# A gated attention, convolution and MLP chain on one core: weights split beside the first window, decay counted from the chunk's end

## Chip, core and metric

One NeuronCore of a Trainium2 chip runs the whole program in one launch. The metric is the device time of one execution in microseconds (us); less is better. The kernel before took 770.61 us (median of three runs).

## What is computed

```python
# attention: q, k, v, alpha are (B=4, H=8, S=768, D=48); alpha lies between 0.8 and 1.0
for t in range(S):
    state = alpha[:, :, t, :, None] * state + np.einsum('bhd,bhe->bhde', k[:, :, t], v[:, :, t])
    y[:, :, t] = np.einsum('bhd,bhde->bhe', q[:, :, t], state)
x = y.transpose(0, 2, 1, 3).reshape(B, S, 384)
# gated convolution: F1 = 1024
h = np.maximum(x @ w_in, 0.0)
conv = sum of conv_w[k] * h shifted by k - 1 tokens, k = 0, 1, 2
x = (h * sigmoid(conv)) @ w_out
# MLP with residual: F2 = 1536
xn = (x - mean) / sqrt(var + 1e-6) * g_ln
out = x + np.maximum(xn @ w_ch1, 0.0) @ w_ch2
```

All of it is float32. The large products use the engine's faster fp32r type: each operand is split into a high part (rounded) and a low part (what is left), and a product is three matmuls, high by high, high by low and low by high.

## The kernel before

**Attention by chunks.** The tokens of one batch are taken in six chunks of 128. For a chunk `u`, TensorE turns the rows of alpha (`a`), of q and k (`qk`); VectorE scans the products of alpha along the chunk (`decay`, the scan of step `a`, L529), divides to get its reciprocal (`inv`, four pieces of 128 columns, L542), and makes `q_hat` = q times decay and `k_hat` = k times the reciprocal (L548, L550). TensorE makes the scores (`sc`), turns `k_hat` (`kt`), sums what the state and the chunk give (`out`), and makes the chunk's update of the state (`upd`). ACT copies scores and keys, POOL masks the scores (L375). VectorE adds the update to the state and multiplies it with the decay at the chunk's last token (`new_state`, L503 and L509, two diagonal blocks each). Step `x` splits the chunk's output into `xt_hi` (ACT) and `xt_lo` (VectorE, L557). The next `qk` but one waits for that `x` and for the state, since both use the same PSUM banks.

**Windows.** Half a batch, 384 tokens, is a window. In its first stage, for each of eight tiles of F1, `hid` is nine matmuls (three for each of three blocks of 128 rows), then ACT copies h and scales it by the middle tap (L445, L449), VectorE adds the two other taps (L565), ACT takes the sigmoid (L453), VectorE multiplies (L571) and rounds to `g_hi` (L577), POOL subtracts to `g_lo` (L380), and `proj` is nine matmuls into three PSUM banks. `hid`, `gate` and `proj` are staggered: `gate` of a tile comes behind `hid` of the next, `proj` three tiles behind `hid`. Then `row` and `norm` do the normalisation, and twelve tiles of F2 go through `z` and `proj2`. The steps of three chunks to come are laid between these by the table `beside` in `window` (chunks A, Bc, Cc): a step stands behind the item that is its key, on every engine.

**Order.** Every engine runs the same plan, a list of steps; each step does on its engine what concerns it, in that order, and semaphores hold the engines together. `FIRST` (from `lead_in`) is run once, then a hardware loop over the first three batches runs the two windows `STEADY`, then `LAST` does the last batch. The lead-in prepares chunks 0 to 4 of the first batch (the fifth up to its scores) and makes all weights: 22 pieces of 512 or 768 columns are loaded by DMAs of the ACT queue into six slots, ACT rounds a piece to its high part (L415), and VectorE (w_in and w_ch1, L492) or POOL (w_out and w_ch2, L365) subtracts to the low part. The slots share their memory with `h`, `cv` and the output rows of the windows, so all pieces must be over (`staging_over`) before POOL clears the borders of `h` (L390, L391) and TensorE starts `hid`.

## Time and profile before

| what | us |
|---|---|
| median of the three runs (769.77, 770.61, 776.35) | 770.61 |
| the profiled execution, its own time | 774.16 |
| its span, first to last instruction | 772.3 |
| TensorE busy (89% of the span) | 686.0 |
| VectorE busy (56%) | 430.9 |
| ScalarE busy (31%) | 238.8 |
| GpSimd busy (18%) | 137.9 |

The page is one execution. Rows name engines PE (TensorE matmuls), DVE (VectorE), ACT (ScalarE), POOL (GpSimd), a line of the kernel and the tiles it writes and reads, as `out<-in`; the name `scratch` stands for slots, `h`, `cv` and output rows alike. "Idle before" is the engine's idle time ahead of an instruction, with what ended it. The granted clock is given as a share of the full 2.4 GHz: 0.50 is 1.2 GHz. A window of the time axis is given in us from the first instruction.

### The profile page before, as it was taken

What the parts mean: (1) busy time and instruction counts of PE and PEld (TensorE: products, weight loads), DVE (VectorE), ACT (ScalarE), POOL (GpSimd) and SP (SyncE); (2) the same over time, 40 slices, a digit from 0 to 9 for tenths busy, and PEclk for the clock granted to TensorE, in tenths of its full rate; (3) what the DMA queues carried; (4) which work ended last, traced back from release to release, by engine and by line L of the source; (5) the groups of instructions that cost most, each with busy time, mean ns of one, the idle gap of its engine ahead of it and who ended that gap; (6) DMA issues with size and microseconds to landing.
All of it is one profiled execution on the core that took longest, in us unless ns stands there. A gap on an engine that the chain in (4) does not pass through costs nothing.

```text
span 772.3 us, 13488 instructions
## 1 busy us (share of the span) xinstructions
PE 686.0 (89%) x5113; PEld 643.0 (83%) x5113; DVE 430.9 (56%) x829; ACT 238.8 (31%) x457; POOL 137.9 (18%) x208
## 2 busy tenths in 40 slices
PE   5677889998998969998899888999799997998698
PEld 4567879987898959997799877998699986998597
DVE  6896953377642874449643585338754395116411
ACT  2454421252213522144211632225321442124111
POOL 2552310023000230013100131002300122003200
PEclk9888999999999999999999999999999999999799
DMA  7881102202202112022021110120220200000000
GB/s 190 219 238 22 31 1 42 42 31 42 42 1 63 21 31 42 1 72 42 1 42 32 53 31 7 36 57 16 42 42 1 73 1 1 1 31 0 1 1 31
DMA packets 108129, 32.29 MB, mean 42 GB/s; under 512 B 100879, under 2 KB 106538, under 8 KB 108074
## 3 DMA queue, kind: packets, MB, share of 16 engines
q1 hardware_dynamic: 99840, 18.88, 12.3%
q10 hardware_dynamic: 8234, 12.60, 4.9%
q8 instruction: 44, 0.72, 0.4%
q14 instruction: 11, 0.09, 0.0%
HBM read 26.75 MB, written 4.72 MB: 41 GB/s over the span
## 4 chain that ended last, share of the span: by engine, by line
issue 56%; PE 21%; DVE 9%; POOL 9%; ACT 2%; DMA 1%; POOLq 0%; ACTq 0%; SPq 0%; DVEq 0%
POOL g_lo L380 6%; PE bank L630 3%; PE bank L632 3%; PE bank L631 3%; PE bank L620 3%; PE bank L622 3%; PE bank L621 3%; DVE scratch L565 1%; DMA q_in<-in_q_dram 1%; DVE k_hat L542 1%; POOL rstd L385 1%; DVE scratch L571 1%; PE bank L673 1%; DVE state L509 1%; DVE decay L529 1%
## 5 line engine op out<-in xcount | busy, mean ns | idle before, releaser
L600 DVE SCALAR_TENSOR_TENSOR g_lo<-bank,g_hi 128x384 fp32r<-128x384 f32 x96 | 53.0, 552 | 179.1 <-ACT g_hi L460 179.1
L460 ACT ACTIVATE g_hi<-bank 128x384 fp32r<-128x384 f32 x96 | 47.1, 491 | 256.2 <-PE bank L622 256.2
L565 DVE SCALAR_TENSOR_TENSOR scratch<-scratch,small_t 128x384 f32<-128x384 f32 x128 | 79.2, 622 | 82.3 <-ACT scratch L449 78.6
L380 POOL TENSOR_TENSOR g_lo<-scratch,g_hi 128x384 fp32r<-128x384 f32 x64 | 66.4, 1038 | 226.0 <-DVE g_hi L577 226.0
L620 PE MATMUL bank<-xn_hi,w_ch_hi 128*128 128x384 f32 x288 | 102.2, 355 | 4.5 <-DVE xn_lo L605 4.5
L630 PE MATMUL bank<-w_ch_hi,g_hi 128*128 128x384 f32 x288 | 99.2, 345 | 0.9 <-DVE g_lo L600 0.9
L622 PE MATMUL bank<-xn_hi,w_ch_lo 128*128 128x384 f32 x288 | 99.8, 346 | 0.0
L621 PE MATMUL bank<-xn_lo,w_ch_hi 128*128 128x384 f32 x288 | 99.5, 345 | 0.0
L632 PE MATMUL bank<-w_ch_lo,g_hi 128*128 128x384 f32 x288 | 97.3, 338 | 0.0
L631 PE MATMUL bank<-w_ch_hi,g_lo 128*128 128x384 f32 x288 | 97.2, 337 | 0.0
L630 PE MATMUL bank<-w_out_hi,g_hi 128*128 128x384 f32 x192 | 68.3, 356 | 25.3 <-POOL g_lo L380 25.0
L542 DVE RECIPROCAL k_hat<-decay 128x128 f32<-128x128 f32 x96 | 84.5, 920 | 1.8 <-PE bank L682 1.8
L620 PE MATMUL bank<-xt_hi,w_in_hi 128*128 128x386 f32 x192 | 69.3, 361 | 10.4 <-POOL scratch L391 6.0
L373 POOL TENSOR_TENSOR tick<-half 128x1 f32<-128x1 f32 x48 | 10.4, 217 | 341.3 <-ACT sc L430 341.3
L621 PE MATMUL bank<-xt_lo,w_in_hi 128*128 128x386 f32 x192 | 67.1, 349 | 0.0
L622 PE MATMUL bank<-xt_hi,w_in_lo 128*128 128x386 f32 x192 | 67.0, 349 | 0.0
L630 PEld LDWEIGHTS bank<-w_out_hi,g_hi 128*128 128x128 f32 x192 | 36.0, 188 | 35.1 <-POOL g_lo L380 35.0
L631 PE MATMUL bank<-w_out_hi,g_lo 128*128 128x384 f32 x192 | 64.9, 338 | 0.0
L632 PE MATMUL bank<-w_out_lo,g_hi 128*128 128x384 f32 x192 | 64.8, 337 | 0.0
L620 PEld LDWEIGHTS bank<-xn_hi,w_ch_hi 128*128 128x128 f32 x288 | 56.0, 194 | 6.2 <-DVE xn_lo L605 5.9
L445 ACT ACTIVATE scratch<-bank 128x385 f32<-128x385 f32 x64 | 31.4, 491 | 90.7 <-DVE scratch L571 78.6
L630 PEld LDWEIGHTS bank<-w_ch_hi,g_hi 128*128 128x128 f32 x288 | 54.3, 188 | 3.0 <-DVE g_lo L600 2.4
(78 smaller groups left out, 1211.9 us busy)
## 6 DMA issues: line engine op xcount, KB each, us to landing
a_in<-in_alpha_dram SPq DMA_DIRECT2D x24, 192.0 KB, 3.4
k_in<-in_k_dram SPq DMA_DIRECT2D x24, 192.0 KB, 2.6
q_in<-in_q_dram SPq DMA_DIRECT2D x24, 192.0 KB, 3.3
v_in<-in_v_dram SPq DMA_DIRECT2D x24, 192.0 KB, 3.2
scratch<-in_moe_w_ch_dram ACTq DMA_DIRECT2D x12, 384.0 KB, 3.9
out_dram<-scratch ACTq DMA_DIRECT2D x24, 192.0 KB, 1.9
scratch<-in_moe_w_in_dram ACTq DMA_DIRECT2D x24, 64.0 KB, 3.2
scratch<-in_moe_w_out_dram ACTq DMA_DIRECT2D x4, 384.0 KB, 4.9
```

Source lines behind the costliest of these rows:

```text
L380: nc.gpsimd.tensor_tensor(g_lo[:, n % LAG, :], cv[:, n % LAG, :], g_hi[:, n % LAG, :].bitcast(F32), ALU.subtract).then_inc(glo_done, 1)
L445: nc.scalar.activation(h[:, n % 2, 1:W + 2], ps_h[n % 2][:, w:w + W + 1], ACT.Relu).then_inc(h_copied, 1)
L460: nc.scalar.activation(g_hi[:, n % LAG, :], ps_h[n % 2][:, 0:W], ACT.Relu).then_inc(zhi_done, 1)
L542: nc.vector.reciprocal(k_hat[:, cols], decay[u % 2][:, cols]).then_inc(inv_done, 1)
L565: nc.vector.scalar_tensor_tensor(out=cv[:, n % LAG, :], in0=h[:, n % 2, w + tap:w + tap + W], scalar=taps[:, tap, n:n + 1], in1=cv[:, n % ...
L600: nc.vector.scalar_tensor_tensor(out=g_lo[:, n % LAG, :], in0=ps_h[n % 2][:, 0:W], scalar=0.0, in1=g_hi[:, n % LAG, :].bitcast(F32), op0=A ...
L620: pe.matmul(dst, hi[:, wcols], x_hi, start=first, stop=False)
L621: pe.matmul(dst, hi[:, wcols], x_lo, start=False, stop=False)
L622: return pe.matmul(dst, lo[:, wcols], x_hi, start=False, stop=last)
L630: pe.matmul(dst, g_hi[:, slot, t], hi[:, wcols], start=first, stop=False, skip_group_check=True)
L631: pe.matmul(dst, g_lo[:, slot, t], hi[:, wcols], start=False, stop=False, skip_group_check=True)
L632: ins = pe.matmul(dst, g_hi[:, slot, t], lo[:, wcols], start=False, stop=last, skip_group_check=True)
```

## The change

**Weights.** Ten pieces (w_in by columns, then w_out) stay in the lead-in, and POOL makes all their low parts. The twelve of w_ch1 (low parts by VectorE) and w_ch2 (by POOL) are made in the first window, one behind each of `gate` 0 to 7 and `z` 0 to 3. There are four slots, in memory of their own, save that the output rows and the slots share it. TensorE waits in the first window for the pieces that a tile needs (`weights_made`). The borders of `h` are cleared at the program's start.

**Lead-in.** It prepares chunks 0 to 3; chunk 4's `qk`, `sc` and `kt` move into the first window, behind `hid` 0 and 1, and chunk 4's later steps come a tile later there. The first window (`FRESH`) and the second are written out ahead of the loop, which then runs two rounds, not three.

**Decay.** VectorE scans alpha from the chunk's end backward into `after` (the product of what follows a token), takes the reciprocal of four columns (`whole`, one number per row and head pair: one over the product of the whole chunk) and scans forward from that into `since` (step `fwd`). `q_hat` is q times `since`, `k_hat` is k times `after`; no key is divided. `new_state` becomes `add_update`, which only adds. The state is multiplied by the chunk's whole product ahead of the chunk that uses it (step `carry`, one product over 128 rows and 384 columns).

```diff
-    NI = 4
-    NSLOT = 6
+    NSLOT = 4
...
-    LOW_BY_POOL = ("w_out", "w_ch2")
...
+    LOW_BY_POOL = ("w_in", "w_out", "w_ch2")
...
+    def add_columns(name, c, parts, first_of, tiles):
+        for f in range(c * tiles // parts, (c + 1) * tiles // parts):
+            needs[first_of, f] = list(range(len(pieces), len(pieces) + CT)) if f == c * tiles // parts else []
+        pieces.extend(column_piece(name, t, c, parts) for t in range(CT))
+
+    def add_rows(name, t, first_of):
+        needs[first_of, t * PER] = [len(pieces)]
+        pieces.append(row_piece(name, t))
+
+    for c in range(2):
+        add_columns("w_in", c, 2, "hid", FT1)
+    for t in range(FT1 // PER):
+        add_rows("w_out", t, "proj")
+    EARLY = len(pieces)
+    for c in range(2):
+        add_columns("w_ch1", c, 2, "z", FT2)
+        for t in range(c * FT2 // PER // 2, (c + 1) * FT2 // PER // 2):
+            add_rows("w_ch2", t, "proj2")
     NPIECE = len(pieces)
...
-        plan = [("a", 0)] + [("inv", (0, i)) for i in range(NI)] + [("qk", 0), ("small", 0), ("a", 1)]
-        left = [("piece", i) for i in range(NPIECE)]
+        plan = [("a", 0), ("fwd", 0), ("qk", 0), ("small", 0), ("a", 1), ("fwd", 1)]
+        left = [("piece", i) for i in range(EARLY)]
 
         def some_pieces(count):
             plan.extend(left[:count])
@@ -91,18 +101,16 @@
         for u in range(n):
             plan += [("sc", u), ("kt", u)]
             if u + 1 < n:
-                plan += [("inv", (u + 1, i)) for i in range(NI)] + [("qk", u + 1)]
-                some_pieces(2)
-                plan += [("out", u), ("upd", u)]
-            if u + 2 < n:
-                plan.append(("a", u + 2))
+                plan.append(("qk", u + 1))
+            some_pieces(2)
+            plan += [("out", u), ("upd", u), ("carry", u + 1)]
+            if u + 2 <= n:
+                plan += [("a", u + 2), ("fwd", u + 2)]
             some_pieces(1)
-            if u + 1 < n:
-                plan.append(("x", u))
-            some_pieces(2)
+            plan.append(("x", u))
...
-                  ("hid", 3): [("x", prev)],
-                  ("gate", 3): [("inv", (A, 0))],
-                  ("proj", 2): [("inv", (A, 1)), ("inv", (A, 2))],
-                  ("proj", 3): [("inv", (A, 3))],
+                  ("hid", 3): [("x", prev), ("carry", A)],
+                  ("proj", 2): [("fwd", A)],
-                  ("proj2", 0): [("inv", (Bc, 0))],
-                  ("z", 2): [("inv", (Bc, 1)), ("inv", (Bc, 2)), ("inv", (Bc, 3))],
+                  ("proj2", 0): [("carry", Bc)],
+                  ("z", 2): [("fwd", Bc)],
-                  ("z", 7): [("x", Bc), ("inv", (Cc, 0))],
-                  ("proj2", 6): [("inv", (Cc, 1)), ("inv", (Cc, 2))],
-                  ("proj2", 9): [("inv", (Cc, 3))],
+                  ("z", 7): [("x", Bc), ("carry", Cc)],
+                  ("proj2", 6): [("fwd", Cc)],
+        if fresh:
+
+            beside |= {("hid", 0): [("qk", prev)],
+                       ("hid", 1): [("sc", prev), ("kt", prev)],
+                       ("gate", 0): [],
+                       ("gate", 1): [("out", prev), ("upd", prev)],
+                       ("gate", 2): [("a", A)],
+                       ("hid", 3): [],
+                       ("gate", 3): [("x", prev), ("carry", A)]}
+            late = iter(range(EARLY, NPIECE))
+            for key in [("gate", f) for f in range(FT1)] + [("z", f) for f in range(NPIECE - EARLY - FT1)]:
+                beside[key] = beside.get(key, []) + [("piece", next(late))]
...
-    FIRST = lead_in(AHEAD + 1)
+    FIRST = lead_in(AHEAD)
+    FRESH = window(AHEAD, 2 * NCH, fresh=True)
...
+        def weights_made(engine, stage_name, f):
+
+            for i in needs.get((stage_name, f), ()):
+                engine.wait_ge(s_wlo[i % NSLOT], i // NSLOT + 1)
...
+            def carry(it, w, u):
+                if u % NCH > 0:
+
+                    dve.wait_ge(update_done, updates_before(it, u))
+                    dve.wait_ge(after_done, chunks(it, u + 1))
+                    nc.vector.tensor_tensor(state[:, :, :], state[:, :, :], after[u % 2][:, :, 0:1].broadcast_to([P, NP, 2 * D]),
+                                            ALU.mult).then_inc(state_done, 1)
...
                         dve.wait_ge(a_turned, chunks(it, n + 1))
                         if n >= 2:
 
+                            dve.wait_ge(state_done, updates_before(it, n - 2))
+                            dve.wait_ge(hats_done, chunks(it, n - 1))
+                        for p in range(NP):
+                            ins = nc.vector.tensor_tensor_scan(out=after[n % 2][:, p, P - 1::-1][:, 0:P], data0=banks(w, n)[0][:, p * P:(p + 1) * P][:, ::-1],
+                                                               data1=ident[:, :], initial=1.0, op0=ALU.mult, op1=ALU.bypass)
+                        ins.then_inc(after_done, 1)
+                    elif what == "fwd":
+
+                        dve.wait_ge(after_done, chunks(it, n + 1))
+                        nc.vector.reciprocal(whole[:, :], after[n % 2][:, :, 0]).then_inc(whole_done, 1)
+                        dve.wait_ge(whole_done, chunks(it, n + 1))
+                        if n >= 1:
+                            dve.wait_ge(q_scaled, chunks(it, n))
                         for p in range(NP):
                             cols = slice(p * P, (p + 1) * P)
+                            ins = nc.vector.tensor_tensor_scan(out=since[:, cols], data0=banks(w, n)[0][:, cols], data1=ident[:, :],
+                                                               initial=whole[:, p:p + 1], op0=ALU.mult, op1=ALU.bypass)
                         ins.then_inc(decay_done, 1)
                     elif what == "qk":
                         dve.wait_ge(qk_turned, chunks(it, n + 1))
+                        dve.wait_ge(decay_done, chunks(it, n + 1))
                         if n >= 2:
 
                             dve.wait_ge(y_done, chunks(it, n - 1))
+                        nc.vector.tensor_tensor(q_hat[n % 2][:, :], banks(w, n)[1][:, :], since[:, :], ALU.mult).then_inc(q_scaled, 1)
+                        if n > 0 and has_update(n - 1):
+
+                            dve.wait_ge(krow_turned, updates_before(it, n - 1) + 1)
+                        elif n > 0:
+                            dve.wait_ge(scores_done, it * (2 * NCH) + 2 * n)
+                        nc.vector.tensor_tensor(k_hat[:, :].rearrange("p (n t) -> p n t", n=NP), banks(w, n)[2][:, :].rearrange("p (n t) -> p n t", n=NP),
+                                                after[n % 2][:, :, 1:P + 1], ALU.mult).then_inc(hats_done, 1)
...
-            staging_over(pe)
             pe.wait_ge(small_done, 1)
-            pe.wait_ge(s_border, 2)
-            with pe.Fori(0, B - 1) as it:
+            run(0, 0, FRESH)
+            run(0, 1, STEADY[1])
+            with pe.Fori(1, B - 1) as it:
```

How VectorE's order in the lead-in changes: one chunk (the fourth), before, from its divisions to the `xt_lo` of the chunk ahead of it.

```order
L542 RECIPROCAL k_hat<-decay 128x128 [waits krow_turned,decay_done]
L542 RECIPROCAL k_hat<-decay 128x128 x3
L548 TENSOR_TENSOR q_hat<-bank,decay 128x512 [waits y_done,qk_turned]
L550 TENSOR_TENSOR k_hat<-bank,k_hat 128x512 [waits inv_done]
L492 SCALAR_TENSOR_TENSOR w_in_lo<-scratch,w_in_hi 128x512 [waits s_whi]
L503 TENSOR_TENSOR state<-bank,state 48x4x48 [waits u_done]
L503 TENSOR_TENSOR state<-bank,state 48x4x48
L509 TENSOR_TENSOR state<-state,decay 48x4x48 [waits state_sum] x2
L529 SCALAR_TENSOR_TENSOR decay<-bank,ident 128x128 [waits state_done,a_turned]
L529 SCALAR_TENSOR_TENSOR decay<-bank,ident 128x128 x3
L492 SCALAR_TENSOR_TENSOR w_ch_lo<-scratch,small_t,w_ch_hi 128x768 [waits s_whi]
L557 TENSOR_TENSOR xt_lo<-bank,xt_hi 128x3x128 [waits xhi_done]
```

The same stretch now, from `q_hat` of that chunk. `after` and `since` are the backward and the forward scan.

```order
L587 TENSOR_TENSOR q_hat<-bank,since 128x512 [waits y_done,decay_done,qk_turned]
L593 TENSOR_TENSOR k_hat<-bank,after 128x512 [waits krow_turned]
L536 TENSOR_TENSOR state<-bank,state 48x4x48 [waits u_done]
L536 TENSOR_TENSOR state<-bank,state 48x4x48
L546 TENSOR_TENSOR state<-state,after 128x384 [waits after_done,update_done]
L566 SCALAR_TENSOR_TENSOR after<-bank,ident 128x128 [waits hats_done,state_done,a_turned]
L566 SCALAR_TENSOR_TENSOR after<-bank,ident 128x128 x3
L572 RECIPROCAL whole<-after 128x4 [waits after_done]
L578 SCALAR_TENSOR_TENSOR since<-bank,whole,ident 128x128 [waits q_scaled,whole_done]
L578 SCALAR_TENSOR_TENSOR since<-bank,whole,ident 128x128 x3
L603 TENSOR_TENSOR xt_lo<-bank,xt_hi 128x3x128 [waits xhi_done]
```

The four divisions and the two weight pieces (L492) have gone; the reciprocal of 128x4 and the second set of scans stand between the first set and `xt_lo`.

How POOL's order at the start of the first window changes. Before, from the border memset, with names of weights in full:

```order
L391 MEMSET scratch 128x2
L392 UNCONDITIONAL_BRANCH
L392 ISA
L380 TENSOR_TENSOR g_lo<-scratch,g_hi 128x384 [waits ghi_done]
L379 REGISTER_ALU
L380 TENSOR_TENSOR g_lo<-scratch,g_hi 128x384 [waits ghi_done]
```

Now, in the first window from its first `gate` on:

```order
L410 TENSOR_TENSOR g_lo<-scratch,g_hi 128x384 [waits ghi_done] x4
L395 TENSOR_TENSOR w_ch2_lo<-scratch,w_ch2_hi 128x768 [waits s_whi]
L410 TENSOR_TENSOR g_lo<-scratch,g_hi 128x384 [waits ghi_done]
L395 TENSOR_TENSOR w_ch2_lo<-scratch,w_ch2_hi 128x768 [waits s_whi]
L410 TENSOR_TENSOR g_lo<-scratch,g_hi 128x384 [waits ghi_done]
L395 TENSOR_TENSOR w_ch2_lo<-scratch,w_ch2_hi 128x768 [waits s_whi]
L410 TENSOR_TENSOR g_lo<-scratch,g_hi 128x384 [waits ghi_done] x2
```

Behind `g_lo` of gates 3, 4 and 5 there is now a subtraction of 768 columns of w_ch2; the memset has gone to the program's start.

How VectorE's order in the `hid` stage of a later window changes. Before, from the scan behind gate 1 to the cast of gate 2:

```order
L529 SCALAR_TENSOR_TENSOR decay<-bank,ident 128x128 [waits state_done]
L529 SCALAR_TENSOR_TENSOR decay<-bank,ident 128x128 x3
L562 REGISTER_ALU
L565 SCALAR_TENSOR_TENSOR scratch<-scratch,small_t 128x384 [waits tap1_done]
L564 REGISTER_ALU [waits tap1_done]
L565 SCALAR_TENSOR_TENSOR scratch<-scratch,small_t 128x384 [waits taps_done]
L555 REGISTER_ALU
L557 TENSOR_TENSOR xt_lo<-bank,xt_hi 128x3x128 [waits xhi_done]
L571 TENSOR_TENSOR scratch<-scratch 128x384 [waits gate_done]
L577 CAST g_hi<-scratch 128x384 [waits out_done,g_done]
```

Now the same stretch:

```order
L566 SCALAR_TENSOR_TENSOR after<-bank,ident 128x128 [waits hats_done,state_done,a_turned]
L566 SCALAR_TENSOR_TENSOR after<-bank,ident 128x128 x3
L611 SCALAR_TENSOR_TENSOR scratch<-scratch,small_t 128x384 [waits tap1_done]
L611 SCALAR_TENSOR_TENSOR scratch<-scratch,small_t 128x384 [waits taps_done,tap1_done]
L603 TENSOR_TENSOR xt_lo<-bank,xt_hi 128x3x128 [waits xhi_done]
L546 TENSOR_TENSOR state<-state,after 128x384 [waits after_done,update_done]
L617 TENSOR_TENSOR scratch<-scratch 128x384 [waits gate_done]
L623 CAST g_hi<-scratch 128x384 [waits out_done,g_done]
```

The product of the state (L546) stands between `xt_lo` and gate 2's product (L617); before, two smaller ones stood behind gate 0.

## Rows read from the trace of the kernel before

**Rows 1.** Busy time by stretch: length, busy us (count), granted clock, DMA share, GB/s

```profile
core 0: us, PE busy (x) PEld busy (x) DVE busy (x) ACT busy (x) POOL busy (x), PEclk, DMA share, GB/s
0.00:63.10 63.10, 37.51 (x393) 30.93 (x393) 51.98 (x83) 27.86 (x43) 30.11 (x44) 0.88 0.76 198
63.10:153.10 90.00, 83.59 (x621) 79.14 (x622) 51.34 (x100) 25.16 (x49) 12.91 (x19) 0.97 0.15 29
245.60:249.00 3.40, 3.27 (x10) 3.28 (x11) 0.00 (x0) 2.37 (x3) 0.00 (x0) 0.50 0.41 140
```

**Rows 2.** Waits of PE, lead-in: total us, times, longest us

```profile
PE bank L660 <- DVE xt_lo L557: 10.0, 3, 3.9
```

**Rows 3.** Timeline of PE, lead-in: start, us, what, idle before and its end

```profile
38.75 0.30 PE L660 MATMUL bank<-ident,q_in 128*128 128x128 f32 x1 [2.58 <-DVE xt_lo L557]
...
41.41 1.13 PE L712 MATMUL bank<-v_in,k_row 128*128 128x96 f32 x8
...
49.19 0.45 PE L660 MATMUL bank<-ident,q_in 128*128 128x128 f32 x1 [3.86 <-DVE xt_lo L557]
...
54.20 1.23 PE L712 MATMUL bank<-v_in,k_row 128*128 128x96 f32 x8
...
63.13 0.68 PE L620 MATMUL bank<-xt_hi,w_in_hi 128*128 128x386 f32 x1 [6.02 <-POOL scratch L391]
```

**Rows 4.** Timeline of DVE, one chunk of the lead-in

```profile
39.01 3.38 DVE L542 RECIPROCAL k_hat<-decay 128x128 f32<-128x128 f32 x4
...
42.85 0.68 DVE L550 TENSOR_TENSOR k_hat<-bank,k_hat 128x512 f32<-128x512 f32 x1
...
44.04 0.73 DVE L503 TENSOR_TENSOR state<-bank,state 48x192 f32<-48x192 f32 x2
44.80 0.72 DVE L509 TENSOR_TENSOR state<-state,decay 48x192 f32<-48x192 f32 x2
45.63 1.37 DVE L529 TENSOR_TENSOR_SCAN decay<-bank,ident 128x128 f32<-128x128 f32 x4
46.91 1.56 DVE L492 SCALAR_TENSOR_TENSOR w_ch_lo<-scratch,small_t,w_ch_hi 128x768 fp32r<-128x768 f32 x1
48.39 0.54 DVE L557 TENSOR_TENSOR xt_lo<-bank,xt_hi 128x384 fp32r<-128x384 f32 x1
48.85 1.00 DVE L492 SCALAR_TENSOR_TENSOR w_ch_lo<-scratch,small_t,w_ch_hi 128x768 fp32r<-128x768 f32 x1
```

**Rows 5.** Timeline of DVE, `hid` stages of the second and the last window

```profile
161.63 0.36 DVE L577 CAST g_hi<-scratch 128x384 fp32r<-128x384 f32 x1
...
165.49 0.36 DVE L577 CAST g_hi<-scratch 128x384 fp32r<-128x384 f32 x1
...
182.42 0.36 DVE L577 CAST g_hi<-scratch 128x384 fp32r<-128x384 f32 x1
...
707.47 1.37 DVE L565 SCALAR_TENSOR_TENSOR scratch<-scratch,small_t 128x384 f32<-128x384 f32 x2 [0.88 <-ACT scratch L449]
...
709.34 0.36 DVE L577 CAST g_hi<-scratch 128x384 fp32r<-128x384 f32 x1
```

**Rows 6.** Chain that ended last, lead-in alone: start, us, what

```profile
8.29 7.20 DMA q_in<-in_q_dram
```

**Rows 7.** Groups by shape: count, busy us, mean ns, idle before, its end

```profile
L600 DVE SCALAR_TENSOR_TENSOR g_lo<-bank,g_hi 128x384 fp32r<-128x384 f32 x96 | 53.0, 552 | 179.1 <-ACT g_hi L460 179.1
...
L430 ACT ACTIVATE sc<-bank 128x512 f32<-128x512 f32 x48 | 26.1, 595 | 92.7 <-PE bank L673 86.6 <-issue 3.7 <-DVE w_ch_lo L492 2.3
```

**Rows 8.** Timeline of POOL: a weight piece, the border, a `g_lo`

```profile
45.84 1.80 POOL L365 TENSOR_TENSOR w_ch_lo<-scratch,w_ch_hi 128x768 fp32r<-128x768 f32 x1 [3.25 <-ACT w_ch_hi L415]
...
62.69 0.10 POOL L391 MEMSET scratch<- 128x2 f32 x1
...
706.67 1.02 POOL L380 TENSOR_TENSOR g_lo<-scratch,g_hi 128x384 fp32r<-128x384 f32 x1 [2.08 <-DVE g_hi L577]
```

**Rows 9.** Timeline of PE, first product after each jump back of the loop

```profile
245.72 0.69 PE L620 MATMUL bank<-xt_hi,w_in_hi 128*128 128x386 f32 x1 [2.40 <-issue]
...
427.01 0.68 PE L620 MATMUL bank<-xt_hi,w_in_hi 128*128 128x386 f32 x1 [1.95 <-issue]
```

More of the change, by code:

```diff
@@ L54, in rows_of_quarters @@
         return [D * hd + (D - Q) * (hd % 2) for hd in range(QT * tile, QT * (tile + 1))]
-    LOW_BY_POOL = ("w_out", "w_ch2")
-    low_by_dve, low_by_pool = [], []
-    for name, dram in (("w_in", w_in), ("w_out", w_out), ("w_ch1", w_ch1), ("w_ch2", w_ch2)):
-        n = dram.shape[1]
-        view = dram.rearrange("(t p) n -> p t n", p=P)
-        parts = -(-n // SEG)
-        per = max(SEG // n, 1)
-        for t in range(0, dram.shape[0] // P, per):
-            for c in range(parts):
-                cols = slice(c * n // parts, (c + 1) * n // parts)
-                made = low_by_pool if name in LOW_BY_POOL else low_by_dve
-                made.append((name, t, t * n + cols.start, per * (cols.stop - cols.start), view[:, t:t + per, cols]))
@@ L69, in gated_attention_conv_mlp_kernel, with column_piece, row_piece @@
-    pieces = []
-    while low_by_dve or low_by_pool:
-        pieces += low_by_dve[:1] + low_by_pool[:1]
-        del low_by_dve[:1], low_by_pool[:1]
+    LOW_BY_POOL = ("w_in", "w_out", "w_ch2")
+    drams = {"w_in": w_in, "w_out": w_out, "w_ch1": w_ch1, "w_ch2": w_ch2}
+    def column_piece(name, t, c, parts):
+        n = drams[name].shape[1]
+        m = n // parts
+        return name, t, t * n + c * m, m, drams[name].rearrange("(t p) n -> p t n", p=P)[:, t:t + 1, c * m:(c + 1) * m]
+    def row_piece(name, t):
+        per = SEG // C
+        return name, t * per, t * per * C, per * C, drams[name].rearrange("(t p) n -> p t n", p=P)[:, t * per:(t + 1) * per, :]
@@ new lines, in gated_attention_conv_mlp_kernel @@
+    PER = SEG // C
+    pieces, needs = [], {}
+    def add_columns(name, c, parts, first_of, tiles):
[7 more added lines that the diff above has]
+        add_columns("w_in", c, 2, "hid", FT1)
@@ L150, in window @@
             for what, n in beside.get(item, ()):
-                if (n[0] if what == "inv" else n) < limit:
+                if what == "piece" or n < limit:
                     plan.append((what, n))
@@ L181, in gated_attention_conv_mlp_kernel @@
         v_in = sb("v_in", [P, H, HP])
-        decay = [sb(f"decay{i}", [P, HB]) for i in range(2)]
+        after = [sb(f"after{i}", [P, NP, P + 1]) for i in range(2)]
+        whole = sb("whole", [P, NP])
+        since = sb("since", [P, HB])
         q_hat = [sb(f"q_hat{i}", [P, HB]) for i in range(2)]
@@ L352, in _ @@
             nc.gpsimd.memset(state[:, :, :], 0.0).then_inc(s_const, 1)
+            for i in range(2):
+                nc.gpsimd.memset(after[i][:, :, P:P + 1], 1.0).then_inc(s_const, 1)
             nc.gpsimd.memset(half[:, :], -0.5).then_inc(s_const, 1)
-            pool.wait_ge(s_const, 7)
+            nc.gpsimd.memset(h[:, :, 0:1], 0.0).then_inc(s_const, 1)
+            nc.gpsimd.memset(h[:, :, W + 2:W + 3], 0.0).then_inc(s_const, 1)
+            pool.wait_ge(s_const, 11)
             nc.gpsimd.affine_select(out=ident[:, :], in_=ident[:, :], compare_op=ALU.not_equal, fill=1.0, base=0,
@@ L387, in _ @@
             run(0, LEAD, FIRST)
[L389 to L392 removed]
+            run(0, 0, FRESH)
+            run(0, 1, STEADY[1])
+            with pool.Fori(1, B - 1) as it:
                 for w in range(NW):
@@ L476, in _ @@
             run(0, LEAD, FIRST)
-            with act.Fori(0, B - 1) as it:
+            run(0, 0, FRESH)
+            run(0, 1, STEADY[1])
+            with act.Fori(1, B - 1) as it:
                 for w in range(NW):
@@ L608, in _ @@
             run(0, LEAD, FIRST)
-            with dve.Fori(0, B - 1) as it:
+            run(0, 0, FRESH)
+            run(0, 1, STEADY[1])
+            with dve.Fori(1, B - 1) as it:
                 for w in range(NW):
```

77 lines of the change are left out of this document (30 added, 47 removed).

## Prediction

> **What bounds the kernel now.** I read the busy time by stage first. The stretch ahead of the first `hid` product lasts 63.1 us and TensorE works in 37.5 of them; VectorE works in 52.0. The first window that follows lasts 90.0 us with TensorE busy in 83.6 [rows 1]. So the eight windows are close to TensorE's own work, and the lead-in is not: there it is idle for 25.6 us. The waits of the lead-in say for whom: 10.0 us in three waits of `qk` for `xt_lo` [rows 2], and 6.02 ahead of the first `hid` for the border memset, which POOL issues behind the last of 22 weight pieces [rows 3]. The timeline of VectorE in one lead-in chunk shows why `xt_lo` is late: four divisions take 3.38 us, the update and its product with the decay 0.73 and 0.72, and weight pieces lie between [rows 4]. TensorE's own steps from `qk` to the end of `upd` take 3.8 us at the full clock (38.75 to 42.54) and 6.2 at half (49.19 to 55.43) [rows 3].
>
> In a window I read the DVE timeline of the `hid` stage. In the last window, where no chunk is left to prepare, a tile takes 3.1 us: VectorE idles 0.88 ahead of the taps and needs 2.23 from there to the end of the cast (707.47 to 709.70) [rows 5]. This is a ring: ACT copies the next `h` only when the product has read the one before. TensorE's 18 matmuls a tile take about 3.2 us, so ring and TensorE are level. Work that is put in that idle time costs only what exceeds 0.88. Work put between taps and product costs all of its time.
>
> **The lead-in.** It loses the fifth chunk, 12 of 22 weight pieces, VectorE's pieces (all ten low parts go to POOL), the divisions, and the border memset. Each chunk gains a second set of scans and the product over 128x384.
>
> First chunk: the scans end at 6.44 as before. Then comes a reciprocal of 128x4 (not in the trace; the nearest is 128x128 at 0.85 [rows 4], so 0.05 to 0.85, and I take 0.2, as it has 4 elements a row), scans 1.37, `q_hat` and `k_hat` 1.3: done at 9.4 instead of 11.0. The queries of chunk 1 landed at 15.49 [rows 6], behind six staged pieces (three of 256 KB, three of 384). Now four of 256 KB are staged, 0.9 MB less at 198 GB/s [rows 1], so 11 to 12; `qk` 1 starts behind `sc` 0 and `kt` 0 at 12.7. Then, at half clock, `out` and `upd` to 18.7, and on VectorE update 0.73, product 0.55 (two over 192 elements a row took 0.72, `xt_lo` over 384 takes 0.54 [rows 4]), scans 1.37, reciprocal 0.2, scans 1.37, `xt_lo` 0.54, with a few 0.1 us steps between: `qk` 2 at 23.7 (before 26.6).
>
> A period from `qk` to `qk` is then 3.8 on TensorE and 4.8 plus steps on VectorE: 9.0 at full clock, 11.4 at half; before, it was 10.4 (38.75 to 49.19) at nearly full clock [rows 3]. `qk` 3 comes at 32.7. Behind it there is no next chunk to hide chunk 3: 3 us for `out` and `upd` of 2, 5 for VectorE's steps (in which TensorE does `sc` 3, and ACT and POOL copy and mask), then `out` 3 and `upd` 3 to 42.6, sum, product, `xt_lo`: 44.6. To this I add 2.0 for half clock (a mean of 0.88 over 63.1 us [rows 1] is 15 us at half; 11 of 47.5, with TensorE on the path for some 0.4 of it, cost 2.2; all at half would make it 51) and 0.9 for POOL's pieces that hold up the 128x384 product (price below). First `hid` at **47.5** instead of 63.1, so **-15.6**. I count under 25 us each for ACT and POOL in it, but their order matters: `x` of a chunk stands behind pieces that wait for a landing, and I found each such landing a few us early.
>
> **The first window** gets `qk`, `sc` and `kt` of chunk 4 and 12 pieces. TensorE's share is 2.9 us and lies in the idle time of a ring that is now longer, so I count the ring alone. ACT now copies scores and keys between `hid` 1 and the first sigmoid, three copies of 0.6 [rows 7]: +1.8.
>
> The pieces cost more than their length. While POOL subtracts a weight piece, VectorE's two-SBUF-source operations do not run: the split at 46.91 took 1.56, alone 1.00, because POOL's piece ran until 47.64; it ended 1.0 after that, or some 0.13 earlier, so it stood still until then [rows 4, 8]. Operations on one PSUM and one SBUF operand do not show this. So in a tile these add up: taps to cast 2.23, `g_lo` 1.02 less 0.13 [rows 5, 8], and the piece. With VectorE's piece of 1.00 that is 4.1 (gates 0 and 1; 4.6 at gate 2, which has the scans too), with POOL's piece of 1.80 less 0.13 it is 4.8 (gates 4 and 5; 5.35 at gate 3 with the product). Six intervals: 27.8 us, where six took 20.8 before (161.63 to 182.42 [rows 5]): +7.0. The piece of gate 6 adds 1.0. The other five lie behind gate 7 and beside `z`, where VectorE idles 179.1 us before 96 instructions, 1.9 each [rows 7]; I count them at nothing, and at 1.0 to 1.8 each if that cover were gone. For the granted clock I add 0.7, since TensorE idles 1.5 us a tile. Sum **+10.5**; from +4 (if POOL's pieces fell into VectorE's idle time) to +18 (if half clock held through the stage).
>
> **The other windows.** The order stays; only VectorE's pieces change. After gate 0 the update loses its product (0.73 is left of 1.45 [rows 4], more under POOL's `g_lo`) and fits into the 0.88, where the interval from cast to cast had been 3.86 instead of 3.1 (-0.77) [rows 5]. The product of 0.55 now stands behind `x`, between taps and product, in full (+0.5). Two divisions (1.7) at one place become reciprocal and scans, 1.6 (-0.1); the single ones (0.85) had fitted. So -0.35 per window; seven make **-2.5** (from 0 to -6, if TensorE's gaps at the stage's end go too).
>
> **The loop.** Its first round is now written out, so it jumps back once less. The two jumps back left TensorE idle for 2.40 and 1.95 us [rows 9], and the clock was at half for 3.4 us behind the first [rows 1], which costs about 1.6 more: **-3.8** on the mean. The entry shows no cost (`hid` starts at 63.13, 0.34 after the memset ended [rows 3, 8]); but there TensorE had stood for 6 us before.
>
> The Trainium skill, "Runtime: NRT & Kernel Launch", section "Instruction fetch mechanics", says that a taken branch whose target lies outside the pages at hand stalls until they are fetched. The two jumps back agree with it (2.40 us). The new entry is an unconditional branch too, now met by an engine at full work; if the rule holds for it, the term of the loop is 0 and the sum 3.8 higher.
>
> **The sum**: -15.6 + 10.5 - 2.5 - 3.8 = -11.4, worked out on one profiled execution (span 772.3, time 774.2). It lies 3.6 us above the median of the three runs; I assume that no edit touches what made it longer, and take the change off the median: 770.6 - 11.4 = 759.2, **759**.
>
> **Rivals.**
> - *The pieces slip in between.* If POOL's pieces mostly find VectorE on PSUM work or idle, the first window costs +4: 752.5. For it: `x`, `qk` and scans read PSUM. Against: at 3.1 us a tile the port already carries 3.1 us of it. 0.14.
> - *The clock falls in the first window.* At half clock `hid` and `proj` take 6.3 us a tile and TensorE bounds it: +18 instead of +10.5, 766.5. For it: in the lead-in, with TensorE idle for two fifths, the clock was 0.88 [rows 1]. Against: each gap here is under 2 us. 0.14.
> - *The loop's entry costs what a jump back does*, 2.2 us of idling and the half clock behind it: 759.2 + 3.8 = 763. The 2.40 and 1.95 speak for it, the 0.34 of the old entry against. 0.10.
> - *Scans run backward are slow.* The decay to the chunk's end is scanned over a reversed row, in PSUM and in SBUF, which no row here shows. At twice 1.37 each chunk pays 1.37 more: four on the lead-in's path (5.5) and some 2 us in each of seven windows (1.4 behind gate 1, where the idle time is used up, and 0.7 ahead of the first `g_lo` of `z`): +20, 779, slower than before. It turns from gain to loss at 0.2 us more a scan (0.54 instead of 0.34). Against: forward scans take 1.37 for 512 elements a row, twice the 0.68 of `k_hat`'s product over as many [rows 4], which looks like arithmetic and not like reading. 0.07.
> - The forecast itself: 0.55, and its own range is 754 to 764.
>
> A measurement here tells about 1% from no change: faster means below 762.9, slower above 778.3. Faster: 0.14, most of the forecast's 0.55 (0.45) and half of the loop's case, 0.64 in all. Slower: 0.07. The rest, 0.29, is same. Eight in ten lie from 749 to 768: on the low side the pieces that slip in with a lead-in at 45, on the high side the clock's case.
>
> **What would show it.** In the trace after, the first `hid` at 47.5 (44.6 to 51), `xt_lo` to `xt_lo` in the lead-in at 9 to 11.4 us, no DVE split ahead of it; in the first window casts of `g_hi` 4.1 to 5.4 us apart against 3.1 to 3.9 in later windows, with VectorE's taps stretched wherever POOL splits `w_ch2`; one idle stretch over 2 us at a `hid` of a new batch instead of two. I am wrong if the first window is as long as the others, if a scan over the reversed row is longer than 0.45 us, or if the first `hid` comes after 52 because ACT or POOL, not VectorE, is last there.

## The result, and the profile after

The changed kernel takes 761.37 us (median of four runs, 757.15 to 761.49), the kernel before beside it 772.48; the ratio is 0.9854, 95% interval 0.9811 to 0.9896, that is 1.5% faster, or 8.0 to 14.6 us. The forecast was 759 us and a fall of 11.4.

The profiled execution has a span of 759.5 us, 12.8 less than the one of before. Busy time by stretch, the lead-in and the first window (columns as in [rows 1]):

```profile
0.00:48.25 48.25, 32.02 (x365) 26.57 (x366) 28.47 (x70) 15.68 (x27) 22.57 (x42) 0.89 0.69 165
48.25:150.00 101.75, 90.14 (x649) 84.64 (x650) 58.33 (x109) 36.02 (x64) 27.06 (x29) 0.93 0.28 70
```

The lead-in is 14.88 us shorter than in [rows 1] (63.13) and the first window 11.76 longer (89.99). The seven windows from there to the end take 609.55 us where they took 619.19: 9.64 less. The sum is -12.76.

The timeline of TensorE in the lead-in, which answers to [rows 3]:

```profile
23.52 0.45 PE L706 MATMUL bank<-ident,q_in 128*128 128x128 f32 x1 [3.69 <-DVE xt_lo L603]
...
34.81 0.31 PE L706 MATMUL bank<-ident,q_in 128*128 128x128 f32 x1 [3.20 <-DVE xt_lo L603]
...
39.08 1.13 PE L758 MATMUL bank<-v_in,k_row 128*128 128x96 f32 x8
40.05 0.60 PE L693 MATMUL bank<-ident,a_in 128*128 128x128 f32 x4
40.58 1.16 PE L719 MATMUL bank<-q_hat,k_hat 48*128 48x128 f32 x16
...
48.25 0.42 PE L666 MATMUL bank<-xt_hi,w_in_hi 128*128 128x386 f32 x1 [2.09 <-DVE xt_lo L603]
```

And of VectorE in one period, which answers to [rows 4]:

```profile
29.54 0.72 DVE L536 TENSOR_TENSOR state<-bank,state 48x192 f32<-48x192 f32 x2 [2.76 <-PE bank L758]
30.30 0.56 DVE L546 TENSOR_TENSOR state<-state,after 128x384 f32<-128x384 f32 x1
30.89 1.36 DVE L566 TENSOR_TENSOR_SCAN after<-bank,ident 128x128 f32<-128x128 f32 x4
32.29 0.18 DVE L572 RECIPROCAL whole<-after 128x4 f32<-128x4 f32 x1
32.50 1.61 DVE L578 TENSOR_TENSOR_SCAN since<-bank,whole,ident 128x128 f32<-128x128 f32 x4
34.03 0.53 DVE L603 TENSOR_TENSOR xt_lo<-bank,xt_hi 128x384 fp32r<-128x384 f32 x1
36.65 0.69 DVE L587 TENSOR_TENSOR q_hat<-bank,since 128x512 f32<-128x512 f32 x1 [2.09 <-PE bank L707]
```

TensorE still waits for `xt_lo` ahead of `qk` 2 (23.52) and `qk` 3 (34.81), and VectorE still waits for the end of `upd` (L758): the two take turns. The last wait of 6.02 for the border [rows 3] is gone.

In the first window VectorE and POOL stand as follows (rows of each engine's timeline, taps L611, product L617, cast L623; POOL's weight piece L395, `g_lo` L410):

```profile
60.48 1.01 DVE L526 SCALAR_TENSOR_TENSOR w_ch_lo<-scratch,small_t,w_ch_hi 128x768 fp32r<-128x768 f32 x1
...
73.20 1.10 DVE L546 TENSOR_TENSOR state<-state,after 128x384 f32<-128x384 f32 x1
74.23 2.92 DVE L611 SCALAR_TENSOR_TENSOR scratch<-scratch,small_t 128x384 f32<-128x384 f32 x2
77.07 0.55 DVE L617 TENSOR_TENSOR scratch<-scratch 128x384 f32<-128x384 f32 x1
77.65 0.36 DVE L623 CAST g_hi<-scratch 128x384 fp32r<-128x384 f32 x1
```

```profile
60.65 1.72 POOL L410 TENSOR_TENSOR g_lo<-scratch,g_hi 128x384 fp32r<-128x384 f32 x1 [2.29 <-DVE g_hi L623]
...
72.89 0.99 POOL L410 TENSOR_TENSOR g_lo<-scratch,g_hi 128x384 fp32r<-128x384 f32 x1 [3.41 <-DVE g_hi L623]
73.85 2.16 POOL L395 TENSOR_TENSOR w_ch_lo<-scratch,w_ch_hi 128x768 fp32r<-128x768 f32 x1
```

While POOL's piece runs from 73.85 to 76.01, two taps that take 1.37 in [rows 5] take 2.92. It holds the other way round as well: `g_lo` takes 1.72 beside VectorE's piece at 60.48. The starts of the eight casts lie 3.81, 4.03, 4.42, 5.19, 4.86, 4.47 and 2.59 us apart.

The first `hid` product of the third and of the fifth window, where the kernel before jumped back [rows 9]:

```profile
238.50 0.42 PE L666 MATMUL bank<-xt_hi,w_in_hi 128*128 128x386 f32 x1
...
419.23 0.44 PE L666 MATMUL bank<-xt_hi,w_in_hi 128*128 128x386 f32 x1 [2.25 <-issue]
```

### The profile page after: what moved, and what is told of

Its sections match the earlier page's. It is cut to its first block, busy times and chain, and to the rows that moved or that the text cites. A ratio compares the mean times of both kernels' runs of the same rounds, so it can differ in the third digit from the quotient of the medians.

```text
span 759.5 us, 13210 instructions
## 1 busy us (share of the span) xinstructions
PE 678.8 (89%) x5113; PEld 638.0 (84%) x5113; DVE 385.6 (51%) x827; ACT 232.1 (31%) x452; POOL 144.5 (19%) x216
## 4 chain that ended last, share of the span: by engine, by line
issue 37%; PE 35%; DVE 10%; POOL 7%; ACT 5%; ACTq 0%; POOLq 0%; DVEq 0%
PE bank L676 5%; PE bank L677 5%; PE bank L678 5%; PE bank L666 5%; POOL g_lo L410 5%; PE bank L668 5%; PE bank L667 5%; DVE scratch L611 3%; DVE scratch L617 2%; PE bank L719 2%; ACT scratch L478 2%; ACT scratch L474 1%; POOL rstd L415 1%; ACT sc L459 1%; PE bank L758 1%
## 5 line engine op out<-in xcount | busy, mean ns | idle before, releaser
L611 DVE SCALAR_TENSOR_TENSOR scratch<-scratch,small_t 128x384 f32<-128x384 f32 x128 | 84.2, 661 | 91.0 <-ACT scratch L478 85.9
L410 POOL TENSOR_TENSOR g_lo<-scratch,g_hi 128x384 fp32r<-128x384 f32 x64 | 67.6, 1057 | 212.5 <-DVE g_hi L623 212.5
L667 PEld LDWEIGHTS bank<-xn_lo,w_ch_hi 128*128 128x128 f32 x288 | 56.0, 194 | 0.0
L668 PEld LDWEIGHTS bank<-xn_hi,w_ch_lo 128*128 128x128 f32 x288 | 55.8, 194 | 0.0
```

The costliest lines, as they stand in the source:

```text
L410: nc.gpsimd.tensor_tensor(g_lo[:, n % LAG, :], cv[:, n % LAG, :], g_hi[:, n % LAG, :].bitcast(F32), ALU.subtract).then_inc(glo_done, 1)
L611: nc.vector.scalar_tensor_tensor(out=cv[:, n % LAG, :], in0=h[:, n % 2, w + tap:w + tap + W], scalar=taps[:, tap, n:n + 1], in1=cv[:, n % ...
L667: pe.matmul(dst, hi[:, wcols], x_lo, start=False, stop=False)
L668: return pe.matmul(dst, lo[:, wcols], x_hi, start=False, stop=last)
```

## The experiments

All numbers in one table; "hid" is the start of the first `hid` product, "window" the length of the first window, both from the run's one profile. e1 to e4 do not touch the lead-in, and their `hid` lies between 46.84 and 50.03 all the same: a shift of a microsecond or two need not be the effect of an edit.

| run | median us | ratio to before | hid | window |
|---|---|---|---|---|
| the change | 761.37 | 0.9854 (0.9811 to 0.9896) | 48.25 | 101.75 |
| e1_carry | 759.11 | 0.9847 (0.9798 to 0.9897) | 46.84 | 101.80 |
| e2_pieces_later | 752.44 | 0.9760 (0.9708 to 0.9811) | 46.86 | 95.92 |
| e3_low_by_dve | 759.92 | 0.9839 (0.9790 to 0.9888) | 50.03 | 98.47 |
| e4_unrolled | 757.10 | 0.9801 (0.9756 to 0.9847) | 48.36 | 101.76 |
| e5_all_weights_first | 763.27 | 0.9918 (0.9890 to 0.9946) | 64.19 | 90.06 |
| e6_before_peeled | 767.23 | 0.9948 (0.9924 to 0.9973) | 59.61 | 89.36 |
| e7_x_first | 753.00 | 0.9772 (0.9744 to 0.9801) | 41.41 | 100.11 |
| e8_union | 744.60 | 0.9647 (0.9612 to 0.9681) | 41.65 | 95.09 |
| e9_before_again | 773.18 (one run) | | 62.18 | 89.34 |
| e10_all_weights_x_first | 764.23 | 0.9903 (0.9874 to 0.9932) | 65.48 | 89.38 |
| e11_divisions_back | 759.08 | 0.9816 (0.9766 to 0.9866) | 48.44 | 101.81 |

**What sets the lead-in: the decay or the weights?**

```diff
-    LOW_BY_POOL = ("w_in", "w_out", "w_ch2")
+    LOW_BY_POOL = ("w_out", "w_ch2")
...
-    NPIECE = len(pieces)
...
+    NPIECE = EARLY = len(pieces)
+    needs = {("hid", 0): list(range(NPIECE))}
...
-    FIRST = lead_in(AHEAD)
-    FRESH = window(AHEAD, 2 * NCH, fresh=True)
+    FIRST = lead_in(AHEAD + 1)
+    FRESH = window(AHEAD, 2 * NCH)
```

> The changed kernel with the weights as before: five chunks and all 22 pieces lie ahead of the first hid product, low parts of w_in and w_ch1 by VectorE, those of w_out and w_ch2 by POOL, in the old order; decay to the chunk's end, the loop and four staging slots as in the changed kernel. Theory W (the stream of the weights sets the lead-in: 12 more pieces through DMA, ACT and POOL): the first hid product comes at 58 to 62 us, the first window falls from 101.75 to about 88.5, and the time is 758 to 762 us: the weights' move gives back in the first window nearly all that it takes out of the lead-in. Theory D (VectorE's divisions set the old lead-in): first hid at 50 to 53, about 752 us, and the move of the weights was a loss. Theory M (the move is what counts, as the terms of the prediction have it, -15.6 and +10.5): 766 us or more.

Theory W has the mechanism, though its numbers were too low: `hid` comes at 64.19 where it had 58 to 62, and 763.27 us lies above its 762. With the new decay but all weights ahead, `hid` is no earlier than in [rows 3], and the wait ahead of it is again for a weight piece:

```profile
64.19 0.66 PE L675 MATMUL bank<-xt_hi,w_in_hi 128*128 128x386 f32 x1 [6.12 <-DVE w_ch_lo L535]
```

So with all weights ahead the new decay takes nothing off the lead-in. One thing stands beside this: e5 has four staging slots and the kernel before six, and ACT waits for landings in it; how much of the 64.19 is due to the slots no run shows. The move of the weights and of the chunk takes 15.9 us in the profiles (64.19 less 48.25) and gives back 11.7 (101.75 less 90.06). By the ratios its net worth is some 5 us (0.9918 less 0.9854 of 771).

**Do divisions matter once the weights are gone?**

```diff
-                plan.append(("qk", u + 1))
+                plan += [("inv", u + 1), ("qk", u + 1)]
...
+                    elif what == "inv":
...
+                        for p in range(NP):
+                            cols = slice(p * P, (p + 1) * P)
+                            nc.vector.reciprocal(k_hat[:, cols], since[:, cols]).then_inc(inv_done, 1)
...
```

> The changed kernel with four divisions of 128x128 on VectorE added for each of chunks 1 to 3 of the lead-in, ahead of q_hat, where the kernel before has them (their results are overwritten and not used). With all weights ahead of the first window the lead-in was no shorter without divisions; here the weights are moved. Theory (with the weights gone the chain of the chunks sets the lead-in, and VectorE idles some 2.2 us between xt_lo and q_hat): each chunk pays 3.4 - 2.2 = 1.2 us, first hid at 51 to 53, 765 us. Rival A (no idle time is left for them): +3.4 for each of three, first hid at 58, 771 us. Rival B (they are hidden): 48 and 761 us.

Rival B holds, my theory does not: `hid` at 48.44, 0.19 later than without.

```profile
34.66 3.38 DVE L587 RECIPROCAL k_hat<-since 128x128 f32<-128x128 f32 x4
37.95 0.63 DVE L594 TENSOR_TENSOR q_hat<-bank,since 128x512 f32<-128x512 f32 x1
38.50 0.68 DVE L602 TENSOR_TENSOR k_hat<-bank,after 128x512 f32<-128x512 f32 x1
```

The divisions fill the 2.1 us in which VectorE waited, and `k_hat` ends 1.24 us later, at 39.18. Nothing waits for it then: behind `qk` 3 TensorE works through `out` 2, `upd` 2 and `a` 4 until 40.8, and only then comes `sc` 3. The path of a period is `qk`, `out`, `upd` on TensorE, then update, product, both scans, reciprocal and `xt_lo` on VectorE, then the next `qk`. In the changed kernel the divisions do not lie on it; the second scans and the reciprocal, which the change adds, do. In the kernel before it was not always so. Between `qk` 3 and `qk` 4, at a granted clock of 0.92, `upd` ended at 42.54 and the update of the state began only at 44.04, without idle time, behind the divisions, both products and a piece [rows 3, 4]. In the period ahead of that, at 0.72, VectorE waited 1.62 us for `upd`.

**Can the scans be taken off that path?**

```diff
-            plan += [("out", u), ("upd", u), ("carry", u + 1)]
+            plan += [("out", u), ("upd", u), ("x", u), ("carry", u + 1)]
...
-            plan.append(("x", u))
```

> The changed kernel with one edit: in the lead-in the copy and the split of x stand right behind the update, ahead of the product of the state, both scans and the piece. Theory (qk waits for xt_lo, which stands behind 3.7 us of VectorE's work that qk does not need): TensorE's waits of 3.69 and 3.20 us ahead of qk and of 2.09 ahead of the first hid shrink, hid starts 3 to 5 us earlier, at 43 to 45 us, 757 us. Rival (VectorE's work for a chunk is serial, scores wait for the scans instead): hid stays at 48 us, and the wait moves from qk to sc.

The theory holds, with more than the amount expected: `hid` at 41.41 and 753.00 us, where 43 to 45 and 757 were forecast. No `qk` waits for `xt_lo` any more; what is late next is the values:

```profile
35.50 1.35 PE L739 MATMUL bank<-q_hat,state 128*32 128x128 f32 x24 [2.63 <-DMA v_in<-in_v_dram]
...
41.41 0.42 PE L665 MATMUL bank<-xt_hi,w_in_hi 128*128 128x386 f32 x1 [1.50 <-DVE xt_lo L602]
```

The granted clock over the lead-in is 0.96 there instead of 0.89; TensorE idles 11.8 us in it instead of 16.2. The same edit on e5, where all weights lie ahead:

> The run with all weights ahead of the first window, with x right behind the update in the lead-in as well. Theory W (with all 22 pieces ahead of it, the stream of the weights sets the lead-in): TensorE's waits of qk go, the last wait for the weights grows instead, and the first hid stays at 58 us or later: 757 to 763 us. Rival (the chain of the chunks on VectorE set it): hid falls by 8 us or more, to 56 or earlier, and the time to 755 or less.

Theory W again, with `hid` at 65.48 and 764.23 us, a little above its range: the waits of `qk` go, the wait for the last weight grows from 6.12 to 7.05, and TensorE idles 5.36 and 5.15 us ahead of two `out` steps.

```profile
65.48 0.66 PE L673 MATMUL bank<-xt_hi,w_in_hi 128*128 128x386 f32 x1 [7.05 <-DVE w_ch_lo L533]
```

**The first window: POOL's pieces.** One run keeps gates 3 to 5 free of pieces, one lets VectorE make the low parts of `w_ch2`.

```diff
-            for key in [("gate", f) for f in range(FT1)] + [("z", f) for f in range(NPIECE - EARLY - FT1)]:
+            for key in [("gate", f) for f in (0, 1, 2, 6, 7)] + [("z", f) for f in range(NPIECE - EARLY - 5)]:
```

> The changed kernel with one edit: in the first window gates 3 to 5 carry no weight piece; the nine pieces from there on follow at gates 6 and 7 and behind z 0 to z 6. Theory (VectorE's ring sets the stage, and POOL's pieces stop it): the intervals between casts 3 to 6 fall from 5.19, 4.86 and 4.47 us to about 3.3, 3.9 and 3.1, the one from cast 6 to 7 rises by 0.7, the first window gets some 3.5 us shorter, 758 us. Rival (TensorE's half clock sets the stage): the intervals fall by under 1 us in sum, 761 us. Second rival (the later pieces are then late for proj2): a wait of TensorE for weights of over 1 us in z, 762 us or more.

```diff
-    LOW_BY_POOL = ("w_in", "w_out", "w_ch2")
+    LOW_BY_POOL = ("w_in", "w_out")
```

> The changed kernel with one edit: the low parts of w_ch2 are made by VectorE (1.00 us a piece) instead of POOL (1.80 us). Theory (while POOL subtracts, VectorE's operations with two operands in SBUF stand still): the intervals behind gates 3 to 5, 14.5 us in sum, fall by about 0.7 us each to 12.4, since VectorE's own piece is shorter than the time it stands still; 759 us. Rival (POOL's pieces run beside VectorE and cost nothing there): VectorE gets 1 us more work in each, the three rise to 17.5, 764 us.

Both go as the ring has it. Without the pieces the three intervals are 3.61, 3.83 and 3.07 us, 4.0 less in sum, and the window is 5.8 us shorter, more than the 3.5 expected: the gap from cast 6 to 7 falls from 2.59 to 0.87 instead of rising. The piece behind gate 6 is one of `w_ch2` there, which POOL makes behind its `g_lo`, and no longer one for VectorE, which stood ahead of that cast. No wait of TensorE for weights appears. With VectorE's pieces the three are 4.47, 4.70 and 3.72: 12.9 in sum against 14.5 (expected 12.4, by the rival 17.5). That run's time says nothing by itself: its lead-in came 1.8 us later in the profile.

```profile
76.52 1.33 DVE L611 SCALAR_TENSOR_TENSOR scratch<-scratch,small_t 128x384 f32<-128x384 f32 x2
```

These are the taps of e3 at the place where the change has 2.92: here a shorter piece (1.0 us) on the busier engine cost less than a longer one (1.8) beside it. The Trainium skill, "Trainium Architecture — The Big Picture", section "What this means for kernel authors", calls the port that VectorE and GpSimd share an exclusive lock and not a split of bandwidth; the 2.92 and the 1.72 above agree.

**The other windows: the product of the state.**

```diff
-                  ("hid", 3): [("x", prev), ("carry", A)],
+                  ("hid", 3): [("x", prev)],
+                  ("gate", 2): [("carry", A)],
```

> The changed kernel with one edit: in the windows behind the first, the product of the state with the decay stands behind the cast of gate 2 instead of behind x at hid 3, that is, in VectorE's idle time ahead of the taps and no longer between taps and product. Theory (ring): the interval between the second and third cast of g_hi falls from 4.35 to 3.8 us, the one behind it stays at 3.1, TensorE's gap ahead of proj 2 falls from 0.8 to 0.9 us to under 0.5, and six windows get 0.55 us shorter each: 758 us. Rival (TensorE is level with the ring, so the gap only moves to the end of the stage): the interval falls, the windows stay as long, 761 us.

The interval falls, from 4.36 to 3.89, but the next one rises from 3.13 to 3.38, so the last cast comes only 0.2 us earlier in each of six windows; the interval of the ratio covers that of the change, and a gain in time is not shown. The reason shows on POOL (`g_lo`, L411) and VectorE (taps, L612):

```profile
164.36 1.25 POOL L411 TENSOR_TENSOR g_lo<-scratch,g_hi 128x384 fp32r<-128x384 f32 x1 [2.94 <-DVE g_hi L624]
```

```profile
164.20 0.55 DVE L547 TENSOR_TENSOR state<-state,after 128x384 f32<-128x384 f32 x1
165.16 1.59 DVE L612 SCALAR_TENSOR_TENSOR scratch<-scratch,small_t 128x384 f32<-128x384 f32 x2 [0.41 <-ACT scratch L479]
```

The product holds up `g_lo` by a quarter of a microsecond, and `g_lo` then holds up the taps by as much.

**The loop.** The last jump back taken out of the change, and the loop's edit alone on the kernel before:

```diff
-            with pe.Fori(1, B - 1) as it:
+            for it in range(1, B - 1):
```

> The changed kernel with one edit: the loop over the two middle batches is written out on TensorE, VectorE, ACT and POOL, so no jump back is left on them. Theory of the record (a jump back costs TensorE 2 to 2.4 us of idling and the half clock behind it): no idle stretch ahead of the first hid product at 419 us (2.25 us in the changed kernel), and 3.8 us less, 757.5 us. Rival (what stalls is any code met for the first time, not the jump back): a gap of like size at 419 us stays, 761 us.

> The kernel before with the loop alone changed: the first round of the loop is written out on TensorE, VectorE, ACT and POOL, so one jump back fewer is left. Theory of the record: no idle stretch at the third window's first hid product (2.40 us before), and with the half clock behind it 3.8 us less on the mean, a ratio of 0.995. Rival (the loop's entry stalls as a jump back does): ratio 1.000 and a gap of 2 us there.

```profile
416.80 0.42 PE L666 MATMUL bank<-xt_hi,w_in_hi 128*128 128x386 f32 x1
```

The row is e4's: no idle time is left there, so the rival (code met for the first time stalls) falls. The median is 4.3 us below the change's; the intervals of the two ratios overlap, so the gap that is gone is the firmer sign. From the last cast of the fourth window to the second cast of the fifth it takes 70.09 us instead of 73.52, 3.4 less. In e6 the ratio is the one expected: 0.9948 is 4.0 us (2.1 to 5.9). Not all of that is shown to be the jump's, since e6's `hid` comes earlier as well; the stretch from the last cast of the second window to the first of the third, where the jump stood, is 67.90 us instead of 71.00 (72.03 in the second profile of before), 3.1 to 4.1 less.

**Where the profile of before is longer than its median.**

> The kernel before, unchanged, for a second profile. Its shown profile lies 3.6 us above the median. Theory: that excess lies in the lead-in, whose first hid comes at 63.13 there and at 59.61 in the run that differs in the loop alone; a second profile has it near 60, and the lead-in's term is then some 3 us smaller on the median than on the one profile. Rival: it lies in the windows, hid at 63 again.

The theory falls: `hid` at 62.18, and the third and the seventh window are 1.3 and 2.1 us longer than in the first profile. The excess has no one place, and why `hid` came 2.6 to 3.5 us earlier in e6, whose edit does not touch the lead-in, stays open.

**The edits together.**

> The changed kernel with four edits together: the product of the state at gate 2 (as in the run with that edit alone), no pieces at gates 3 to 5, the loop written out, and x right behind the update in the lead-in. Theory (four places, none of which hides another): the traces of the single runs give -1.2 for the product, -5.8 for the pieces, -3.9 for the loop and -8.5 for x, 19 us in sum, 742 us, a ratio of about 0.963 to the kernel before. Rival (the two edits ahead of and in the first window share a gain, since an earlier window meets its weights later): a wait of TensorE for weights in the first window, 746 us or more.

744.6 us, 16.8 us below the median of the change, against 19 forecast, and a ratio of 0.9647 to the kernel before: four places that hide little of one another. No wait for weights appears in the first window.

```profile
0.00:41.65 41.65, 30.00 (x366) 24.35 (x366) 28.59 (x70) 15.91 (x27) 22.89 (x42) 0.96 0.81 191
41.65:136.74 95.09, 85.78 (x650) 80.03 (x650) 54.43 (x110) 36.03 (x64) 26.23 (x29) 0.98 0.30 75
```

## Why the prediction was right, and where its reasons were not

- **Lead-in, -15.6: -14.88 in the profiles.** `qk` 2 was put at 23.7 and came at 23.52, the first `hid` at 47.5 and came at 48.25. The number held, one reason did not. I had the new decay make VectorE's part of a period shorter. But with all weights ahead it takes nothing off (e5, with the reserve on its slots), and divisions put back into the new one cost nothing (e11). The 14.88 come from one chunk's period less (10.44), from a start 3.07 earlier at `qk` 2, as forecast, from 0.87 between `qk` 2 and `qk` 3, and from 0.50 behind the last `qk`. The wait for the weights had to go for this, as e5 shows, but in its place stands the rest of the last chunk. A period is no shorter than before: 11.3 us, against 12.2 and 10.4. It was put at 9.0 for the full clock and 11.4 for half. TensorE's part of it (23.52 to 29.50) took 6.0 instead of 3.8, at a granted clock of 0.50 in `qk` and 0.66 in `out` and `upd`; the second scans are 1.61 and not 1.37. `qk` 3 thus came at 34.81 instead of 32.7, and 13.4 us instead of 11.9 lay behind it. The 2.9 added for clock and POOL's pieces covered most of these 3.6, but they were clock for the most part: the product, for which 0.9 was added, was held up only once, by 0.5 and ahead of `qk` 2 (1.05 at 18.51).
- **First window, +10.5: +11.76.** The mechanism was right: e2 takes the pieces away, e3 moves them, and the intervals follow. Six intervals were forecast at 27.8 and took 26.8, 6.0 more than before [rows 5]; the start cost 2.5 instead of 1.8, the piece at gate 6 1.6 instead of 1.0, as POOL's `g_lo` stretches beside VectorE's piece. The other 1.6 us come behind the last cast, where the pieces were counted at nothing. (The split at 46.91 [rows 4] ended 0.83 behind POOL's piece, so the 0.13 taken off for it should have been 0.17.) The rivals "the pieces slip in" and "the clock falls" fail: the pieces are not hidden, and the clock is 0.93 over the window, against 0.97.
- **Other windows, -2.5: some -5 to -6.** Up to the last cast of `g_hi` the parts came as worked out: the first interval 3.85 to 3.03 or 3.10 where nothing else disturbs it (-0.77 forecast), the second 3.89 to 4.36 (+0.5), the one with reciprocal and scans 3.71 to 3.84 (-0.1 forecast; the scans' duration was 0.24 too short). That is -0.2 and not -0.35 a window, and six windows have it, not seven: the last has no chunk. But the term was counted for the `hid` stage alone, and most of the gain lies behind it. The sixth window shows it best, since no jump, no weight piece and no half clock falls into it (before, then after):

```profile
517.79:607.68 89.89, 84.08 (x660) 78.65 (x659) 52.41 (x104) 26.90 (x55) 14.41 (x23) 1.00 0.14 32
508.45:597.15 88.70, 83.06 (x660) 78.27 (x659) 47.03 (x104) 26.88 (x55) 14.41 (x23) 1.00 0.15 33
```

It is 1.19 us shorter. In e6, with the old decay, it takes 89.94, and in the other runs with the new decay 88.21 to 88.78. Only 0.23 lie ahead of the last cast. Another 0.51 lie between it and the first `proj2`, where TensorE waited before and waits no longer:

```profile
564.53 0.44 PE L630 MATMUL bank<-w_ch_hi,g_hi 128*128 128x384 f32 x1 [0.28 <-DVE g_lo L600]
```

VectorE made the state's product with the decay (0.72) ahead of that `g_lo`; now `carry` stands behind it. No run tests this step alone. The last 0.45 come in small steps: `z` and `proj2` of a tile take 3.13 us instead of 3.17 in every kernel with the new decay, and why is open (the tiles' places in SBUF changed as well). The third window, with no jump ahead of it in e6 and after, is 0.72 shorter (90.24 and 89.52). The second window goes with the sixth (89.69 in e6, 88.50 after). If three of the six are like the sixth and three like the third, they make 5.7, an estimate. By the ratios e5 (new decay and new loop, four slots) is 2.3 us ahead of e6 (new loop), 0.9918 against 0.9948 with intervals that overlap, although its `hid` comes 4.6 us later.

- **Loop, -3.8.** e6 gives -4.0 and e4 -4.3, the stretches around the jump alone 3.1 to 4.1. The entry costs nothing: the product at 238.50 follows without a gap. By the Trainium skill's rule on taken branches ("Runtime: NRT & Kernel Launch", section "Instruction fetch mechanics") it could have stalled; the jump back agrees with the rule, the entry shows no stall.
- **Backward scans.** 1.36 us for four, as forward: that rival falls.
- **The sum.** I took the sum off the median of before and not off its profile. The -11.4 agrees with the ratio (-11.3 of 771), but in part by luck: the other windows gave twice their term, and the lead-in (0.7), the first window (1.3) and perhaps the loop gave less than theirs. The two profiles differ by 12.8, of which 9.64 lie in the seven last windows where 6.3 were forecast. The windows' 5.7 and 3.1 for the jump make 8.8 of that. The rest is no more than what stretches at half clock move from run to run: they come and go in equal windows, whose last parts then differ by 1.4 us. By the ratios the change is a ladder of three steps: the loop 4.0 (e6), the new decay with its four slots 2.3 (e5), the move of the weights and of the chunk 4.9 us.

## What to carry to other kernels

Before a chain is shortened, follow it through both engines: in the changed kernel the costliest operation on VectorE would have lain beside TensorE's work (e11), and the split of `x`, which TensorE waited for, stood behind scans that it needed only later. Price an operation that is taken away at every place where it stood: the new decay paid little in the lead-in and more in the later windows, behind the stage that I had counted. Work moved out of a lead-in has a price where it lands: look at the ring that the pieces fall into and at what runs beside them on the other engine (taps of 2.92 us instead of 1.37 here), and put them where the ring has slack. Moving that one step ahead was worth 6 us by the ratios (0.9772 against 0.9854), more than half of what the whole change brought.
